# GpSimd subtracts every second weight piece in the first chunk of a three-stage fp32 kernel

**Trace summary.** How to read it: one execution, slowest core, us unless ns; L and a number is a source line. 1 busy time by engine, 2 the same in 40 slices (tenths; PEclk the granted TensorE clock), 3 DMA queues, 4 the chain that set the end, 5 groups by cost and what they waited for, 6 DMA issues and landing times.

```text
span 1144.1 us, 18511 instructions
## 1 busy us (share of the span) xinstructions
PE 1113.6 (97%) x6648; PEld 1019.9 (89%) x6648; DVE 683.4 (60%) x1478; ACT 554.0 (48%) x1101; POOL 284.0 (25%) x340
## 2 busy tenths in 40 slices
PE   5899999999999999999999999999999999999998
PEld 4777777777999999999999999999999999999997
DVE  6999989987997878887887983221121211211211
ACT  5988998998564454454545554331121121211211
POOL 5999999994000000000000005610000000000000
PEclk9999999999999999999999999999999999999999
DMA  6443344323321000000000014410000000000001
GB/s 147 96 95 81 93 107 106 86 71 104 111 65 29 1 1 0 0 0 0 0 0 0 19 37 111 104 41 13 1 28 0 0 28 0 28 0 0 28 1 28
DMA packets 32060, 47.45 MB, mean 41 GB/s; under 512 B 5888, under 2 KB 15104, under 8 KB 32000
## 3 DMA queue, kind: packets, MB, share of 16 engines
q1 hardware_dynamic: 31408, 45.96, 15.6%
q10 hardware_dynamic: 592, 0.72, 0.2%
HBM read 41.94 MB, written 4.72 MB: 41 GB/s over the span
## 4 chain that ended last, share of the span: by engine, by line
PE 72%; POOL 18%; DVE 5%; issue 3%; ACT 1%; DMA 1%; POOLq 0%; DVEq 0%; ACTq 0%
POOL prob L964 8%; PE YB L350 5%; PE YB L352 5%; PE YB L351 5%; PE HB L350 5%; PE HB L351 5%; PE HB L352 5%; PE AB L350 5%; PE OB L418 4%; PE BB L352 4%; PE OB L417 4%; PE AB L351 4%; PE AB L352 4%; PE BB L351 4%; PE BB L350 4%; PE OB L416 4%
## 5 line engine op out<-in xcount | busy, mean ns | idle before, releaser
L915 DVE TENSOR_TENSOR bc<-AB,bc 128x384 f32<-128x384 f32 x72 | 40.1, 557 | 261.5 <-ACT bc L697 261.5
L697 ACT ACTIVATE bc<-BB 128x384 f32<-128x384 f32 x72 | 35.3, 491 | 262.0 <-PE BB L352 259.1
L944 POOL TENSOR_TENSOR W<-stage,W 128x512 fp32r<-128x512 f32 x32 | 43.2, 1373 | 439.5 <-ACT W L493 439.3
L350 PE MATMUL YB<-g_hi,W 128*128 128x384 f32 x384 | 130.0, 339 | 3.8 <-DVE W L827 2.2
L352 PE MATMUL YB<-g_hi,W 128*128 128x384 f32 x384 | 129.9, 338 | 0.0
L351 PE MATMUL YB<-g_lo,W 128*128 128x384 f32 x384 | 129.6, 338 | 0.0
L350 PE MATMUL HB<-x_hi,W 128*128 128x384 f32 x384 | 129.5, 337 | 0.0
L351 PE MATMUL HB<-x_lo,W 128*128 128x384 f32 x384 | 129.2, 336 | 0.0
L352 PE MATMUL HB<-x_hi,W 128*128 128x384 f32 x384 | 129.1, 336 | 0.0
L731 DVE TENSOR_REDUCE nmax<-S 128x1 f32<-128x576 f32 x144 | 105.4, 749 | 11.5 <-PE S L268 9.6
L505 ACT ACTIVATE e_sb<-S,nmax 128x576 f32<-128x576 f32 x144 | 105.6, 745 | 8.0 <-DVE nmax L731 5.0
(11 more groups left out here) (86 smaller groups left out, 2587.1 us busy)
## 6 DMA issues: line engine op xcount, KB each, us to landing
stage<-w SPq DMA_DIRECT2D x68, 256.0 KB, 2.7
qk_raw<-qkT SPq DMA_DIRECT2D x31, 288.0 KB, 4.0
v_sb<-v SPq DMA_DIRECT2D x16, 320.0 KB, 3.7
qk_raw<-qkT SPq DMA_DIRECT2D x31, 144.0 KB, 3.5
out<-xT SPq DMA_DIRECT2D x17, 256.0 KB, 2.6
qk_raw<-qkT SPq DMA_DIRECT2D x31, 128.0 KB, 3.9
qk_raw<-qkT SPq DMA_DIRECT2D x31, 16.0 KB, 3.6
qk_raw<-qkT ACTq DMA_DIRECT2D x1, 288.0 KB, 5.0
```

The lines of the kernel that those rows point to most:

```text
L350: pe.matmul(o, w_hi, m_hi, start=first, stop=False)
```

**Timings so far.**

| what | before |
|---|---|
| median of the runs | 1146.37 us |
| the profiled execution's own time, and its span | 1145.9 us, 1144.1 us |
| PE, DVE, ACT, POOL busy | 1113.6, 683.4, 554.0, 284.0 us |
| POOL busy from 60 to 100, 100 to 140, 140 to 180 us | 37.43, 37.43, 37.48 us of 40 |
| all idle time of POOL that a wait ended, from 16 to 263 us | 0.2 us (for rinv) |
| the chain that ended last, share of the span | PE 72%, POOL 18%, DVE 5%, issue 3% |
| PE's longest waits for DVE after 290 us | 1.8, 1.6, 0.3 us |

**Computes.**

```python
scores = scale * np.matmul(q, k.transpose(0, 1, 3, 2))
thresh = np.max(scores, axis=-1, keepdims=True) - tau
scores = np.where(scores >= thresh, scores, -1000000000.0)
attn = np.exp(scores - np.max(scores, axis=-1, keepdims=True))
attn = attn / (np.sum(attn, axis=-1, keepdims=True) + 1e-09)
x = heads_side_by_side(np.matmul(attn, v))          # 2304 x 512
h = x @ w_in                                        # 512 x 2048
g = h * np.tanh(np.where(h > 20.0, h, np.log1p(np.exp(np.minimum(h, 20.0)))))
y = g @ w_out                                       # 2048 x 512
out = ((y @ w_a) * (y @ w_b)) @ w_out2              # 512 x 1536, twice, and 1536 x 512
```

**Patch.** Each of the two subtracting engines gets a semaphore of its own. GpSimd takes pieces 0, 1 and every odd one from 9 on, VectorE the rest. From block 2 on, two pieces are handled in a block instead of one, so that piece 31 comes in block 9 and not in block 15; ScalarE copies 16 pieces ahead of that loop instead of 18. In the first pair of heads GpSimd runs `sums(0, 0)` and `normalise(0, 0)` ahead of `split_lo(1, 0)` instead of behind it.

```diff
-        BY_POOL, AHEAD1, AHEAD2 = 2, 18, 6
+        AHEAD1, AHEAD2 = 16, 6
+        BY_POOL = [0, 1] + list(range(9, NW1, 2)) + list(range(NW1 + AHEAD2, NW1 + NW2))
+        def lo_done(q):
+            if q in BY_POOL:
+                return s_wlo_pool, BY_POOL.index(q) + 1
+            return s_wlo, q + 1 - sum(n < q for n in BY_POOL)
...
-                    pe.wait_ge(s_wlo, PLACE1[2 * f + 1] + 1)
+                    pe.wait_ge(*lo_done(PLACE1[2 * f + 1]))
...
                     ff1_block(c, f, first, last)
-                    if first and AHEAD1 + f - begin < NW1:
-                        weight_hi(AHEAD1 + f - begin)
+                    if first and AHEAD1 + 2 * (f - begin) < NW1:
+                        weight_hi(AHEAD1 + 2 * (f - begin))
+                        weight_hi(AHEAD1 + 2 * (f - begin) + 1)
...
                     if first and f < 2:
-                        for q in range(10, 13) if f == 0 else range(13, AHEAD1):
+                        for q in (10, 12) if f == 0 else (14,):
                             weight_lo(q)
                     g_lo_of(F, f)
-                    if first and f > 1 and AHEAD1 + f - 2 < NW1:
-                        weight_lo(AHEAD1 + f - 2)
+                    if first and f > 1 and AHEAD1 + 2 * (f - 2) < NW1:
+                        weight_lo(AHEAD1 + 2 * (f - 2))
...
             for m in range(PAIRS):
                 sums(m - 1, 1)
                 normalise(m - 1, 1)
-                split_lo(m + 1, 0)
+                if m:
+                    split_lo(m + 1, 0)
...
                 sums(m, 0)
                 normalise(m, 0)
+                if m == 0:
+                    split_lo(m + 1, 0)
                 split_lo(m + 1, 1)
             sums(PAIRS - 1, 1)
             normalise(PAIRS - 1, 1)
-            pool.wait_ge(s_wlo, NW1 + AHEAD2)
-            for q in range(NW1 + AHEAD2, NW1 + NW2):
+            for q in BY_POOL[2:]:
                 weight_lo(q)
```

More of the change, by code:

```diff
@@ L101, in build @@
         s_stage = [sem(f"s_stage{i}") for i in range(4)]
-        s_whi, s_wlo = sem("s_whi"), sem("s_wlo")
+        s_whi, s_wlo, s_wlo_pool = sem("s_whi"), sem("s_wlo"), sem("s_wlo_pool")
         s_xh, s_xl = sem("s_xh"), sem("s_xl")
@@ L212, in _ @@
                 if before:
-                    sp.wait_ge(s_wlo, before[-1] + 1)
+                    sp.wait_ge(*lo_done(before[-1]))
                 src = w1[ORDER1[q], :, :] if q < NW1 else w2[q - NW1, :, :]
@@ L365, in h_step @@
                 if first:
-                    pe.wait_ge(s_wlo, PLACE1[2 * f] + 1)
+                    pe.wait_ge(*lo_done(PLACE1[2 * f]))
                 if first and f == 0:
@@ L393, in ab_step @@
                 if first:
-                    pe.wait_ge(s_wlo, NW1 + 3 * f + 2)
+                    pe.wait_ge(*lo_done(NW1 + 3 * f + 1))
                 if first and f < 2:
@@ L406, in o_step @@
                 if first:
-                    pe.wait_ge(s_wlo, NW1 + 3 * f + 3)
+                    pe.wait_ge(*lo_done(NW1 + 3 * f + 2))
                 if first and f == 0:
@@ L491, in weight_hi @@
                 if q == FEW:
-                    act.wait_ge(s_wlo, q)
+                    act.wait_ge(*lo_done(NW1 + AHEAD2 - 1))
+                    act.wait_ge(*lo_done(q - 1))
                 act.activation(w_slot(ORDER1[q] if q < NW1 else q, 0), stage[stage_of[q]][:], ACT.Copy).then_inc(s_whi, 1)
@@ L891, in weight_lo @@
                 sub(w_slot(at, 1), stage[stage_of[q]][:], w_slot(at, 0).bitcast(f32)).then_inc(s_wlo, 1)
-            dve.wait_ge(s_wlo, BY_POOL)
             weight_lo(2)
@@ L902, in _ @@
             weight_lo(8)
-            weight_lo(9)
             ff1_chunk(0, True, False)
@@ L944, in weight_lo @@
                 pool.tensor_tensor(w_slot(at, 1), stage[stage_of[q]][:], w_slot(at, 0).bitcast(f32),
-                                   ALU.subtract).then_inc(s_wlo, 1)
+                                   ALU.subtract).then_inc(s_wlo_pool, 1)
             def sums(p, late):
@@ L978, in _ @@
                 normalise(m - 1, 1)
-                split_lo(m + 1, 0)
+                if m:
+                    split_lo(m + 1, 0)
                 if m == PAIRS - 1:
-                    for q in range(BY_POOL):
-                        weight_lo(q)
+                    weight_lo(0)
+                    weight_lo(1)
                 sums(m, 0)
                 normalise(m, 0)
+                if m == 0:
+                    split_lo(m + 1, 0)
                 split_lo(m + 1, 1)
```

**Forecast.** TensorE was taken to set the pace in the first layer's first chunk and GpSimd to limit attention. The sum -5.4 + 2.3 = -3.1 us gave 1143.2 us, 8 times in 10 between 1140.6 and 1145.8.

**After the run.** Change in run time: +0.28%.

The kernel became slower: median 1148.34 us (12 runs, 1147.98 to 1149.07) against 1145.84 us for the kernel before in the same comparison (12 runs, 1143.97 to 1146.48), a ratio of 1.0028 with a 95% interval of 1.0021 to 1.0036. That is 2.5 us more; the forecast was about 3 us less.

What follows compares the result with a forecast made beforehand.

Steps and rivals of the forecast that it cites:

- 5.4 us gained in the first layer's first chunk: First layer's first chunk: three TensorE waits and the clock dip should go, 1.6 + 0.3 + 1.8 + 1.7 = 5.4 us.
- 2.3 us lost in attention: Attention, first pair: GpSimd idles from about 15.95 to 18.15 us awaiting the reciprocal; its work moves back about 2.3 us.
- a weight piece on GpSimd costs nothing: First layer's first chunk: GpSimd is idle, and 1.37 us a piece against a block of about 4.1 us leaves room.
- the 0.2 us: Attention: GpSimd's waits from 16 to 263 us sum to 0.2 us, so nothing behind has slack for the delay.
- the forecast's strongest way to the other side: TensorE's late pair 1 start doubles the start loss to some 5 us; ScalarE's second copy gives back 1.5 us: 1147.5 us.
- The gain's own terms: First layer's first chunk: waits for g_lo 1.6, piece 30 0.3, piece 31 1.8, and the clock dip 1.7 us.
- TensorE's three waits for VectorE in the chunk: First layer's first chunk: waits of 1.61 us for g_lo, 0.34 for piece 30, 1.82 for piece 31 should go.
- a dip of TensorE's clock: First layer's first chunk, behind the piece 31 wait: granted clock 0.83 costs 10 x 0.17 = 1.7 us, which should go.

**Why the prediction was wrong.**

It forecast 1143.2 us, 3.1 us faster than 1146.37: 5.4 us gained in the first layer's first chunk less 2.3 us lost in attention. The kernel became 2.5 us slower (1148.34 against 1145.84).

**The step that failed** was that a weight piece on GpSimd costs nothing, to VectorE either: "GpSimd is idle there, and its 1.37 us a piece against a block of about 4.1 us leaves room." GpSimd has the room, but while it subtracts, VectorE stands. A VectorE operation of 0.55 us took 1.65 us in each of seven blocks, VectorE's block grew from 3.90 to 5.0 us, past TensorE's 4.15 us, and TensorE, which then ran at VectorE's pace, waited six times for g_lo, the low part that VectorE subtracts (3.3 us). With this part of the change alone, the split of the first pair left where it was, the kernel took 1145.23 us against 1144.63 for the kernel before measured beside it, so it gained nothing where 5.4 us were forecast. With the same order, loads, copies and waits, but GpSimd filling its tile without reading anything, it took 1139.05 us; with VectorE doing all the subtractions itself 1140.67 us. The pieces on GpSimd are thus what cost the gain, 6.2 and 4.6 us by these two. The fill is also 1.1 us shorter than the subtraction; but it too ran beside VectorE operations, and they kept their 0.55 us.

**The main cause of the slowdown** that was measured is the other part, GpSimd's first sums and normalisation put ahead of a split: alone it took 1146.29 us against 1144.63, +1.7 us of the 2.5, and the weights' part alone +0.6 (its interval reaches down to -0.2). In the traces of the whole change 2.15 us of 2.4 arise in attention. This was forecast at 2.3 us, for the reason that the traces show. GpSimd is the limit of attention (before the change its waits from 16 to 258 us summed to 0.2 us), and it then stood 2.06 us waiting for a reciprocal that VectorE's program has behind three row maxima. Attention's last sums came 2.15 us later. The step was right and its size within the interval of 0.8 to 2.9 us. One reading under it was not: the 0.2 us was said to reach to 263 us, but a wait of 1.23 us for ScalarE's copy of a weight piece ends at 258.45, and one of 2.89 us for VectorE stands before the last sums. They could have taken up the loss; in the kernel after they are 1.22 and 2.87 us, so they did not. Nor did the loss double by TensorE's late start in the second pair, the forecast's strongest way to the other side: the late sums of the first pair start 2.34 us later than before (28.61 against 26.27), and the last sums of attention 2.15 us.

**The gain's own terms** were sound but for the clock: TensorE's three waits for VectorE in the chunk, of 1.6, 0.3 and 1.8 us, vanished, and with the fill in place of GpSimd's subtractions the time fell by 5.6 us where 5.4 were forecast for the chunk. That agreement is in part luck. Some 0.8 us of the 5.6 lie in attention, in the profiled executions (last sums at 265.87 against 266.63), while from there to the chunk's drain the traces have 84.3 us instead of 90.3, which is 6.0 us. And the 1.7 us forecast for a dip of TensorE's clock behind the 1.8 us wait is no steady cost. With the new order of the first pair alone the kernel has the same 1.82 us wait, but not the dip, as its window shows (stretch, length, busy time of PE, PEld, DVE, ACT and POOL, granted clock, DMA share, GB/s):

```profile
350.00:360.00 10.00, 8.18 (x47) 7.86 (x46) 5.38 (x10) 4.48 (x10) 0.00 (x0) 1.00 0.19 53
```

The kernel before has a granted clock of 0.83 there. The twelve matmuls behind the wait take 3.67 us with the dip (352.71 to 356.38) and 2.22 us without it (355.24 to 357.46), so it cost 1.45 us where it came, not 1.7. It is in one execution and not in the other, and one profile is no measure of it.

**The warning was in the trace of before.** In the second layer GpSimd already subtracts while VectorE makes the low part g_lo. The timelines of GpSimd and VectorE in the kernel before, there:

```profile
720.77 4.12 POOL L944 TENSOR_TENSOR W<-stage,W 128x512 fp32r<-128x512 f32 x3 [2.12 <-ACT W L493]
...
722.18 1.55 DVE L827 TENSOR_TENSOR g_lo<-bc,g_hi 128x384 fp32r<-128x384 f32 x1 [1.42 <-ACT g_hi L704]
```

The g_lo subtraction takes 1.55 us there, and 0.56 us where GpSimd is idle (at 999.51 us). VectorE has slack in that stage, and TensorE waits for nothing from 690 to 770 us, so it cost no time. The forecast looked at GpSimd's durations only. Attention does not give the warning as clearly, though both engines are over 90% busy side by side: there VectorE's large operations read the scores from PSUM.

The Trainium skill, "SBUF — State Buffer", section "Who interferes with whom", states it as a rule: a VectorE instruction with two SBUF inputs contends with a GpSimd instruction that reads SBUF, and not with one that only writes it, and the two take turns for whole instructions. The traces here agree: 1.65 us instead of 0.55 beside the subtraction, 0.55 beside the fill.

**What to carry to other kernels.**

Before work goes from VectorE to an idle GpSimd, look at where both engines already run at once and compare the duration of the same VectorE operation with GpSimd busy and idle; with operands in SBUF on both sides a moved piece cost VectorE 1.1 us here, more than the 0.6 us that it saved. Loading and splitting two pieces per block was worth 4.0 us with VectorE doing all of it; it was the offload beside it that hid the gain. On an engine that is the limit of its stage, an operation that waits for another engine is not moved ahead of one that is ready: 2.06 us of idle time at the start were 2.15 us at the end of attention, 250 us later.

**What the runs showed of the hardware.**

VectorE and GpSimd shut each other out, and the form of the operation decides. In the kernel after, GpSimd's and VectorE's timelines from 293 to 298 us (merged by time) have three cases close together:

```profile
293.28 1.30 POOL L951 TENSOR_TENSOR W<-stage,W 128x512 fp32r<-128x512 f32 x1 [2.07 <-ACT W L501]
293.40 0.56 DVE L858 SCALAR_TENSOR_TENSOR m_hn<-m_n,HB 128x384 f32<-128x384 f32 x1
293.87 1.26 DVE L836 TENSOR_TENSOR W<-stage,W 128x512 fp32r<-128x512 f32 x1
...
295.95 1.30 POOL L951 TENSOR_TENSOR W<-stage,W 128x512 fp32r<-128x512 f32 x1 [1.36 <-ACT W L501]
295.99 1.47 DVE L848 TENSOR_SCALAR m_u<-m_u 128x384 f32<-128x384 f32 x1
```

The product m_hn reads HB, a PSUM tile, as its second input, and runs in its usual 0.56 us under GpSimd's subtraction. The weight subtraction reads two SBUF tiles and takes 1.26 us instead of 0.69. The clamp of m_u, the last row, has one SBUF input only, and still takes 1.47 us instead of 0.35. The Trainium skill, "SBUF — State Buffer", section "Who interferes with whom", names this too: `tensor_scalar` can run in a mode that uses both of VectorE's port pairs, and then contends with GpSimd. That the clamp was in this mode is not shown by itself here; its 0.35 us for 384 columns, against 0.55 us for the two-input operations of the same size, agrees.

GpSimd operations with one SBUF tile as input take part in it too. The end of attention in the kernel before shows it, GpSimd and VectorE merged by time:

```profile
266.46 0.69 DVE L827 TENSOR_TENSOR W<-stage,W 128x512 fp32r<-128x512 f32 x1
266.63 0.62 POOL L952 TENSOR_SCALAR den<-ssum 128x5 f32<-128x5 f32 x1 [2.89 <-DVE prob L751]
...
267.40 1.74 DVE L827 TENSOR_TENSOR x_lo<-xT,x_hi 128x1536 fp32r<-128x1536 f32 x1
267.71 3.20 POOL L964 TENSOR_SCALAR ptail<-ptail,rinv,fill 128x576 f32<-128x576 f32 x1
```

Beside VectorE's subtraction of two SBUF tiles, GpSimd's small addition for the sums takes 0.62 us instead of 0.25. One normalisation, 0.83 us elsewhere, takes 3.20 us: from 267.40 to 270.38 us VectorE runs three such subtractions one behind the other, and GpSimd is done 0.5 us after the last. Here it is GpSimd that stands.
